# A log of decays ahead of the reciprocal's correction, and near scores in four tiles of 32

### What does this kernel compute?

```python
mag = sqrt(a_re * a_re + a_im * a_im)
scale = minimum(mag, 0.999) / (mag + 1e-06)
a_re, a_im = a_re * scale, a_im * scale
for t in range(S):                       # S = 768, state [B, H, 48, 48], complex
    S_re, S_im = a_re[t] * S_re - a_im[t] * S_im + outer(k[t], v[t]), a_re[t] * S_im + a_im[t] * S_re
    y[t] = q[t] @ S_re
```

### What does the change do?

In the loop VectorE makes the log of decays between the two halves of the reciprocal's correction; before, it made it behind the correction and the ratio. GpSimd's wait for the log, ahead of the keys to the end, is left as it is. The near scores are four products of 32 x 32 for each head instead of two of 64 x 64; the block right of the diagonal in each 64 is written by the products of level 32 either way. In the start TensorE runs 44 products of 8 columns more.

```diff
+TILE = 32
+LINE_FILL = 44
                 for h in heads(hf):
-                    for j in range(0, P, C):
-                        ts = slice(j, j + C)
-                        mm = nc.tensor.matmul(ps_s[ts, h * C:h * C + C], kd[:, h, ts], qd[:, h, ts],
+                    for j in range(0, P, TILE):
+                        ts = slice(j, j + TILE)
+                        at = h * C + j % C
+                        mm = nc.tensor.matmul(ps_s[ts, at:at + TILE], kd[:, h, ts], qd[:, h, ts],
                                               start=True, stop=True, tile_position=(0, j))
                 mm.then_inc(s["gram_near"], 1)
...
+            def fill_lines(products):
+                for _ in range(products):
+                    nc.tensor.matmul(ps_u[0:W0, 0, 0:W0], tri_half[:, 0:W0], tri_half[:, 0:W0], start=True, stop=True)
+
             def start():
...
                 sum_spans(0, 0, 1)
+                fill_lines(LINE_FILL)
                 keep_running(FIRST_RUN)
...
-            def invert(m):
-
+            def check_inverse(m):
                 dve.wait_ge(s["log_den_inv"], after("log_den_inv", m))
                 nc.vector.tensor_tensor(den[:], den[:], den_inv[:], ALU.mult).then_inc(s["newton"], 1)
+
+            def mend_inverse(m):
                 dve.wait_ge(s["newton"], after("newton", m))
                 nc.vector.scalar_tensor_tensor(den_inv[:], den[:], 2.0, den_inv[:], ALU.subtract, ALU.mult
                                                ).then_inc(s["den_inverted"], 1)
...
                 if u == 1:
                     left_side(m3, other)
-                    invert(m3)
+                    check_inverse(m3)
+                    log_decay(m2, parity)
+                    mend_inverse(m3)
                     ratio(m3, other)
-                    log_decay(m2, parity)
```

More of the change, by code:

```diff
@@ L1286, in start @@
                 square_sum(1)
-                invert(0)
+                check_inverse(0)
+                mend_inverse(0)
                 ratio(0, 0)
@@ L1291, in start @@
                 denominator(1)
-                invert(1)
+                check_inverse(1)
+                mend_inverse(1)
                 angle(0)
@@ L1310, in start @@
                 left_side(2, 0)
-                invert(2)
+                check_inverse(2)
+                mend_inverse(2)
                 ratio(2, 0)
```

### What did one profiled run look like?

One profiled execution on the slowest core, in us unless ns is written; L12 is line 12 of the kernel. 1 busy time (PEld: TensorE's weight loads), 2 busy tenths in 40 slices (PEclk: granted clock), 3 DMA queues, 4 the chain that ended last, 5 costly groups with the idle time before them and its releaser, 6 DMA issues.

```text
span 1116.0 us, 36429 instructions
## 1 busy us (share of the span) xinstructions
PE 1047.9 (94%) x14142; PEld 976.1 (87%) x14142; DVE 794.4 (71%) x1787; ACT 515.4 (46%) x975; POOL 437.4 (39%) x474
## 2 busy tenths in 40 slices
PE   3799999999999739899999999999999999999998
PEld 2588888888888628899999999999999999999998
DVE  6889999999997888856756756856865865864222
ACT  7778888888885233224224214224314314323322
POOL 6555566666656238315214214313303403402501
PEclk9999999999999859999999999999999999999999
DMA  6334444443343341140030030030030030030000
GB/s 135 77 70 92 92 92 90 87 89 81 85 89 82 115 163 65 30 135 1 21 134 0 21 134 0 21 129 5 21 120 14 21 113 21 21 113 21 19 3 22
DMA packets 163610, 73.74 MB, mean 66 GB/s; under 512 B 140016, under 2 KB 158192, under 8 KB 163568
## 3 DMA queue, kind: packets, MB, share of 16 engines
q1 hardware_dynamic: 160496, 63.73, 21.9%
q0 software_dynamic: 3072, 9.44, 2.6%
HBM read 63.71 MB, written 9.44 MB: 66 GB/s over the span
## 4 chain that ended last, share of the span: by engine, by line
PE 77%; DVE 10%; issue 6%; ACT 3%; DMA 2%; POOL 1%; DVEq 1%; SPq 0%; ACTq 0%; POOLq 0%
PE tb L2266 27%; PE acc L1882 8%; PE acc L1884 7%; PE acc L1883 7%; PE tb L1882 2%; PE tb L1884 2%; PE tb L1883 2%; PE ps_u L911 2%; DVE x L1171 2%; PE ps_t L867 2%; PE ps_s L937 1%; PE ps_s L926 1%; PE ps_y L970 1%; PE ps_y L976 1%; PE ps_r L1786 1%
## 5 line engine op out<-in xcount | busy, mean ns | idle before, releaser
L2077 ACT CAST ab_high<-ab 128x384 fp32r<-128x384 f32 x95 | 48.9, 514 | 222.7 <-DVE ab L2162 206.8
L1930 POOL TENSOR_TENSOR w_low<-w1s,w_high 128x384 fp32r<-128x384 f32 x64 | 65.6, 1034 | 144.3 <-ACT w_high L2015 144.3
L2162 DVE TENSOR_TENSOR ab<-tb,a_sb 128x384 f32<-128x384 f32 x95 | 52.8, 556 | 97.2 <-PE tb L2266 91.8
L1855 POOL DMA_INDIRECT xg<-x_rows,tok_next x24 | 24.9, 1038 | 212.0 <-issue 209.3
L2266 PE MATMUL tb<-x_high,wb_high 128*128 128x384 f32 x288 | 99.7, 346 | 0.0
L1882 PE MATMUL acc<-wo_high,ab_high 128*128 128x384 f32 x288 | 98.1, 341 | 0.1
L2067 ACT COPY a_sb<-tb 128x384 f32<-128x384 f32 x96 | 46.0, 479 | 112.8 <-PE tb L2266 112.8
L2266 PE MATMUL tb<-x_high,wa_high 128*128 128x384 f32 x288 | 97.4, 338 | 0.0
L1884 PE MATMUL acc<-wo_high,ab_low 128*128 128x384 f32 x288 | 97.4, 338 | 0.0
L1883 PE MATMUL acc<-wo_low,ab_high 128*128 128x384 f32 x288 | 97.0, 337 | 0.0
L2266 PE MATMUL tb<-x_high,wb_low 128*128 128x384 f32 x288 | 96.5, 335 | 0.0
(11 more groups left out here) (383 smaller groups left out, 2989.3 us busy)
## 6 DMA issues: line engine op xcount, KB each, us to landing
w1s<-in_moe_w SPq DMA_DIRECT2D x8, 1536.0 KB, 6.4
w2s<-in_moe_w SPq DMA_DIRECT2D x8, 1152.0 KB, 9.5
a_re_in<-in_a_re SPq DMA_DIRECT2D x30, 192.0 KB, 3.2
a_im_in<-in_a_im SPq DMA_DIRECT2D x30, 192.0 KB, 3.7
qk<-in_q SPq DMA_DIRECT2D x24, 192.0 KB, 2.8
qk<-in_k SPq DMA_DIRECT2D x24, 192.0 KB, 3.3
vv<-in_v SPq DMA_DIRECT2D x48, 96.0 KB, 3.0
x_rows<-ysb SPq DMA_DIRECT2D x24, 192.0 KB, 2.8
```

The lines of the kernel that those rows point to most:

```text
L1930: nc.gpsimd.tensor_tensor(w1p[1][:, f % NW1, :, :], w1_tile(f), w1p[0][:, f % NW1, :, :].bitcast(F32), ALU.subtract).then_inc(s["w1_low"], 1)
L2077: nc.scalar.copy(abp[0][:, f % 2, :], ab[:, f % 2, :]).then_inc(s["ab_high"], 1)
L2162: nc.vector.tensor_tensor(ab[:, f % 2, :], tb[(2 * f + 1) % 4][:, 0:CAP], a_sb[:, f % 2, :], ALU.mult).then_inc(s["ab_made"], 1)
```

### How long did it take before?

| | |
|---|---|
| median of 3 runs | 1118.74 us (1116.77 to 1119.31) |
| profiled execution, its own time | 1117.75 us |
| its span, granted PE clock (mean) | 1116.0 us, 0.982 |
| PE busy | 1047.9 us, 94% |
| DVE busy | 794.4 us, 71% |
| ACT busy | 515.4 us, 46% |
| POOL busy | 437.4 us, 39% |

### What happened to the run time?

The edit cost 0.92% of the run time.

The changed kernel took 1126.63 us in the median (1123.77 to 1129.27), the kernel before 1116.24 us beside it; the ratio is 1.0092 with a 95% interval of 1.0076 to 1.0108. It is slower, and lies above the forecast range, which ended at 1126 us. The profiled execution took 1125.52 us with a span of 1123.8 us; that of before 1117.75 us and 1116.0 us.

The account below looks back on a forecast made before the run. The prediction took each pass to be bound by TensorE waiting behind DVE's scaled keys, delayed by sharing with GpSimd. Ten passes at +0.1 to +0.4 us summed to near +2.5 us: 1121.2 us, range 1114.5 to 1126.

Parts of the forecast that it names:

- The sign: Whole kernel: forecast slower, near +2.5 us; chances 0.48 slower, 0.25 within 0.2%, 0.27 faster.
- the mechanism that was forecast: Attention loop: the earlier log starts GpSimd's products against DVE's correction and ratio, costing those two 0.6 to 1.0 us together.
- The next step: Each loop pass: mask and scaled keys come later, 0.57 us of slack covers part, TensorE loses 0.1 to 0.5 us.
- this price: Near scores in the loop: 16 products with 32 columns take 0.45 us where 16 with 64 take 0.69 us.
- a gain of 0.1 us a pass: Near scores in the loop: smaller tiles credited only 0.1 us a pass, since the next products wait for DVE's scaled keys.
- a term put at nothing: Outside the loop: no cost for more instructions; only the start's 44 small products counted, about 1 us at most.
- The other side of the forecast: Loop: sharing costs nothing, TensorE keeps 0.69 us a pass, the kernel takes 1112 us; chance of faster 0.27.
- The sum of the forecast: Loop: ten passes times +0.1 to +0.4 us, near +2.5 us, giving 1121.2 us.

### Why was the prediction right in its sign and wrong in its size?

The kernel became slower, as forecast, by 10.4 us in the medians (ratio 1.0092, 1.0076 to 1.0108) where 2.5 us were forecast on a before that measured 1118.74 us. Two things make it up, about half each, and the forecast had only the beginning of the first: the early log, once the near scores are small, costs 4.8 us in the nine passes of the traces, through a lower TensorE clock in three of them; and the smaller near scores with the small products cost more outside of the loop than the 1.8 us that they gain inside. The sign owes something to luck: the mechanism that was forecast, by itself, left the kernel level with before (ratio 1.0007).

**The early log, through GpSimd and the clock.** The forecast said that GpSimd, let go by the earlier log, would run against DVE's last operations and cost them 0.6 to 1.0 us. It did: the ratio took 1.57 us instead of 0.96, and GpSimd's two products 3.02 instead of 1.99. The Trainium skill, Advanced Engine Details and Errata, section GPSIMD Details, says that GpSimd shares a read and a write interface with VectorE and conflicts with those of its instructions that run in a 2-port mode or have two inputs in SBUF. The stretched ratio, with two inputs out of SBUF, agrees; the correction, which has two as well, does not, for it kept 0.95 us with 0.45 us shared. The forecast also missed that the angle, which before met GpSimd and took 1.26 us, would now run alone in 0.94 us, so that DVE lost 0.3 us in all; but the scaled keys, which stand between the two, still came 0.5 us later. The next step failed: that each pass would then lose 0.1 to 0.5 us on TensorE, 0.1 to 0.4 us net of 0.1 us gained by the near scores (by its own terms the lower end is nothing), and ten passes near 2.5 us. A pass at full clock became shorter, 28.5 us instead of 28.7, since the smaller near scores took 0.46 us instead of 0.69. (The forecast priced 16 products of 32 columns at 0.45 us; the change makes 32, so that this price came out is luck.) What costs is rarer: TensorE, done sooner, waited 0.71 and 0.21 us for the scaled keys, and in three of nine passes the granted clock then fell to 1.2 GHz; those took 30.0 us. With GpSimd made to wait for the ratio instead of the log, and nothing else changed, the ratio took 0.96 us, no pass of the traced execution fell to the lower clock, and the kernel took 1121.95 us instead of 1126.63. With the early log alone, on the larger near scores, the sharing was as large, the wait for the scaled keys 0.5 us at most and the kernel level with before (1116.82 against 1116.53 us). So neither part makes the slow passes by itself; the two together do. That they come by the clock is read from the traces; no run held the clock and kept the wait. The clock granted over whole executions fits it: it was 0.970 to 0.977 in the six of the changed kernel and 0.978 to 0.980 in the six with the log put back behind the ratio. With GpSimd made to wait it was 0.975 to 0.980 in five, and the trace is of one with 0.980.

**The tiles of 32 and the small products, outside of the loop.** The forecast gave the smaller near scores a gain of 0.1 us a pass and no cost, and the 44 small products at most 1 us. In the loop the tiles gave 0.2 us a pass. But with the log put back behind the ratio, and both tiles and small products kept, the kernel took 1123.26 us, still slower than before by a ratio of 1.0052 (1.0032 to 1.0073), with all passes at 28.5 us. In its trace the loss lies in the start (4.8 us) and in the chunks behind the loop (4.4 us), where TensorE stopped for up to 3.5 us between products that no semaphore divides, and ran on at a lower granted clock (0.69 in the last 5.6 us of the start). So the second step that failed is a term put at nothing: the forecast counted the time of the products, and no cost of having more instructions. That TensorE also stops where the profile shows no semaphore was in the trace of before: stops of 0.25 and 1.24 us stood there.

What the stops wait for is shown only at its strongest. Without the 44 small products the kernel took 1210.07 us: 8 to 9 packets of instructions of 16 KB were then loaded in each pass, where the changed loop, from 97 to 212 us, loads none, and TensorE stopped for up to 3 us in the passes. The Trainium skill, Runtime: NRT & Kernel Launch, section Instruction fetch mechanics, says that an engine's instructions are fetched in blocks of 16 KiB, 256 instructions, with 128 KiB held for TensorE, and that a taken branch to a target outside of the current window of two pages stops the engine for a fetch. The packets of 16 KB agree. A pass of the changed loop runs some 870 products and as many weight loads. By the Trainium skill's 256 instructions a block that is an estimated seven blocks, and as the loop went back to its start without a load, a window of two pages does not fit TensorE here. How many blocks are held no run here shows. Near scores of 32 in the loop alone, with those of 64 in the start and behind it and the loop after the same number of instructions, did not take the loss away (1120.70 us, ratio 1.0060), though in both traces of such kernels the stretch behind the loop took no more than 0.5 us over the 36.98 us of before, against 2.6 to 4.4 us in three traces with tiles of 32 there. But with the early log alone, on tiles of 64, it was 2.3 us over, too. So the count of instructions behind the loop may be a part; in the start the count was kept, and its share is not shown. Whether it is that count, the size of the loop, its place, or the loads of data that the fetch meets behind it (the DMA engines were busy for 0.89 of the six microseconds in which the changed kernel's long stop begins) stays open.

**The gain that the early log was to bring.** The other side of the forecast was 0.69 us a pass won back on TensorE, if the sharing cost nothing. With the sharing taken away TensorE did start its sums without a wait, and then stood 0.5 us in each pass for ACT's exponential of the decay to the end, which ACT reaches only behind other work that starts at the turned queries and keys and not at the log. Passes took 28.53 us with the log early and without sharing, and 28.53 us with the log put back. The likeliest gain was nil, and the trace before had it: ACT ran without a gap from the turned queries at 196.10 us to the end of that exponential at 201.37 us, and TensorE's sums of angles started at 201.52 us. The sum of the forecast rightly leaves this gain out, but gives no reason.

### What carries over to other kernels?

A wait that an earlier result would end is worth only the way to the next wait: follow the other engines' chains from the same point before crediting it. When a result is made earlier, ask which engine is let go by it and what it will run against; a semaphore that looks idle may be keeping two engines apart, and can be moved to the later result (here worth 4.7 us). In a loop of some 1,740 small TensorE instructions a pass their count, and probably their place, can decide the time: look for idle time put down to issue, and for instruction packets inside the loop, before adding or splitting products.

### What was not expected of the hardware?

- Taking 44 products of 8 columns, 1.25 us of work, out of the start made the program 83 us slower (1126.63 to 1210.07 us): instructions were then loaded in every pass.
- The same waits of 0.71 and 0.21 us were followed by a lower granted clock in three of nine passes and by the full clock in the others.
- Of two DVE operations that met GpSimd's keys to the end only one was stretched: the correction kept 0.95 us with 0.45 us shared, the ratio went from 0.96 to 1.57 us.
